# Loading the values of a pair of attention heads with seven DMA issues in place of ten

## The chip, the cores and the metric

The kernel runs on one core of a Trainium2 chip. The metric is the device time of one execution in microseconds (us). Before the change it is 474.31 us, the median of 3 runs (473.28 to 474.96).

## What is computed

The program is one sliding-window attention with a few always visible first keys (sinks), followed by two feed-forward stages.

```python
scores = q @ k.T / sqrt(64)                  # 2 batches x 8 heads x 768 positions, head size 64
keep = (key < 4) | (0 <= query - key < 128)  # 4 sinks, window of 128
a = softmax(where(keep, scores, -1e9))
x = a @ v                                    # heads side by side: 1536 tokens x 512
x = relu(x @ w_in)**2 @ w_out                # 512 -> 2048 -> 512
h = x @ w2_in                                # 512 -> 1024
out = (layernorm(h * softmax(h)) * g_ln) @ w2_out
```

All arrays are float32. The arrays are laid out on the host; `v` is stored as heads x 128 rows x 7 chunks x 64, where chunk 6 holds copies of the first sixteen value rows.

## The kernel before

The work of every engine is written out by hand; engines meet only at semaphores.

**Attention** takes the sixteen heads as eight pairs. The two heads of a pair lie on the two halves of the partitions for the scores. A pair's 768 queries are six blocks of 128, taken in three steps (m = 0, 1, 2) of two blocks. TensorE does for each step, in the order of the loop in `banded_attention` of the tensor block (L1520 to L1539): `turn_units` (L1470), which transposes the probabilities of two blocks; `weigh` (L1492), which multiplies an earlier step's probabilities with values; `score_group` (L1432), which makes the scores of a step four steps ahead. VectorE adds the mask and takes the row minimum (`mask_group`, L990), inverts the row sums (`invert`, L1010), and copies half of what was transposed (`copy_turned`, L1019). ScalarE takes the exponentials (`exp_block`, L641), copies the other half (L652) and takes `x` out (`x_high`, L658). GpSimd scales the probabilities (`scale_block`, L581). After pair 5, ScalarE and VectorE each put the first two pieces of the next stage's weights in between (`w_in_first`, L695 and L1112).

**Values.** `v_sb` holds the values of a pair as they lie in 128-key chunks, `v_mix` tiles that are put together from half a chunk and sixteen sink rows, in two forms e = 0 and 1. Both have two buffers, b = p % 2. The rows of `v_mix` that no load writes are set to zero once by GpSimd (L560), and SyncE waits for that (`mix_zero`) in the first two pairs.

**Loads.** All loads are issued by SyncE, one after another, and there is one queue. The order at the start is: the first pair's queries and keys in four parts (`load_first_qk`), the second pair's (`load_qk(1)`), the values of pairs 0 and 1 (`load_v`, ten issues each: two for `v_sb` at L443, and for each head four for `v_mix` at L448 to L451), the gain (L466), and then, once the path is chosen (L501), `banded_loads` (L477):

```python
sp.wait_ge(scores_done, NP)
load_qk(2)
for p in range(2, PAIRS):
    if p < LAST:
        sp.wait_ge(scores_done, NP * p)
        load_qk(p + 1)
    sp.wait_ge(pv_done, 2 * (p - 1))
    load_v(p)
    if p in W1_AT:                     # {3: 1, 5: 2}
        load_w1(W1_AT[p])
```

So the queries and keys of pair 2 may be loaded when the scores of pair 0 are done (NP = 5 signals of `scores_done`), and are issued only after the value loads of pairs 0 and 1. Each DMA adds 16 to `v_in[b]`, and TensorE waits in `weigh(p, 0)` for 16 * V_LOADS per pair in that buffer. `score_group(p, 0)` waits for `qk_in[b]`.

**The feed-forward stages** follow on TensorE without a pause between them; their weights are loaded by the same queue.

Of the kernel before, what the change touches and what calls it, by code (L numbers as in the profile page):

```python
# [8 lines left out]
P = 128  # L9
NBH = BATCH * HEADS  # L10
PAIRS = NBH // 2
QB = SEQ // P
# [8 lines left out]
HQ = P // 2  # L21
ROW_BAND = P + HQ + SINK_CAP
TAIL = ROW_BAND - P
# [32 lines left out]
def build(nc, q_t, k_t, v, limits_in_dram, w1_in, w1_out, w2_in, w2_out, g_ln, out):  # L56
# [50 lines left out]
    v_sb = att.take("v_sb", [P, 2, 2, QB, HEAD_DIM])  # L107
    keep_sinks = att.take("keep_sinks", [P, SINK_CAP])
    v_mix = att.take("v_mix", [P, 2, 2, 2, LATE, HEAD_DIM])
# [192 lines left out]
    def sem(name):  # L302
        return nc.alloc_semaphore(name)
# [4 lines left out]
    v_in = [sem("v_in_even"), sem("v_in_odd")]  # L308
# [10 lines left out]
    mix_zero = sem("mix_zero")  # L319
# [80 lines left out]
    def wait(eng, semaphore, count):  # L400

        if isinstance(count, int) and count <= 0:
            return
        eng.wait_ge(semaphore, count)

    QK_LOADS = 2
    V_LOADS = 2 + 2 * 4
    WARM_UPS = 6

    def wait_projected(eng, n):  # L410
# [18 lines left out]
    with block as block:  # L429

        @block.sync
        def _(sp):
# [6 lines left out]

            def load_v(p):  # L440
                b = p % 2
                for u in range(2):
                    sp.dma_start(v_sb[:, b, u, :, :], v[2 * p + u, :, 0:QB, :]).then_inc(v_in[b], 16)  # L443
                if p < 2:
                    sp.wait_ge(mix_zero, 1)
                for u in range(2):
                    sinks = v[2 * p + u, 0:SINK_ROWS, QB, :].rearrange("(i s) d -> s i d", i=LATE)
                    sp.dma_start(v_mix[P - TAIL:HQ, b, u, 0, :, :], sinks).then_inc(v_in[b], 16)  # L448
                    sp.dma_start(v_mix[HQ:P, b, u, 0, :, :], v[2 * p + u, 0:HQ, 2:QB, :]).then_inc(v_in[b], 16)
                    sp.dma_start(v_mix[0:HQ, b, u, 1, :, :], v[2 * p + u, HQ:P, 1:QB - 1, :]).then_inc(v_in[b], 16)  # L450
                    sp.dma_start(v_mix[HQ:TAIL, b, u, 1, :, :], sinks).then_inc(v_in[b], 16)  # L451

            def load_first_qk():

# [7 lines left out]
            load_first_qk()  # L462
            load_qk(1)
            load_v(0)
            load_v(1)
            sp.dma_start(gain[:, :], g_ln).then_inc(gain_in, 16)  # L466

# [9 lines left out]
            def banded_loads():  # L477
# [9 lines that stand above are left out]
                    if p in W1_AT:  # L487
                        load_w1(W1_AT[p])
                for part in range(len(W1_AT) + 1, W1_EARLY + 1):
                    load_w1(part)  # L490
# [57 lines left out]
        def _(pool):  # L548
# [8 lines left out]
                               base=0, pattern=[[-1, P]], channel_multiplier=1).then_inc(pool_const, 1)  # L557

            pool.wait_ge(pool_const, 4)
            pool.memset(v_mix[:, :, :, :, :, :].rearrange("p b u e i d -> p (b u e i d)"), 0.0).then_inc(mix_zero, 1)  # L560

            def band_mask(mask, kept):

# [394 lines left out]
        def _(dve):  # L958
# [266 lines left out]
            def e_sum(q, n):  # L1225

                prod, part, _, _ = SUM_OF[n]
                if n == 2:
                    dve.wait_ge(e_snap_done, SNAPS * (q + 1))
                    first = e_snap(3)  # L1230
                else:
                    dve.wait_ge(e_prod, NPROD * q + prod + 1)
                    dve.wait_ge(e_snap_done, SNAPS * q + part + 1)
                    first = ps[:, E_BANK[q % 2][prod], :]
                dve.tensor_tensor(e_snap(E_HOME[n]), first, e_snap(part), ALU.add).then_inc(e_sum_done, 1)  # L1235
# [192 lines left out]
        def _(pe):  # L1428
# [63 lines left out]
            def weigh(p, m):  # L1492

                b = p % 2
                if m == 0:
                    pe.wait_ge(v_in[b], 16 * V_LOADS * (p // 2 + 1))
                    wait(pe, x_lo_done, 2 * p - 1)
                if m == 2:
                    wait(pe, x_lo_done, 2 * p)
                pe.wait_ge(pt_low, NG * p + m + 1)  # L1500
                pe.wait_ge(pt_high, NG * p + m + 1)
                own = lambda j: lambda u: v_sb[:, b, u, j, :]
                mix = lambda e, i: lambda u: v_mix[:, b, u, e, i - 2, :]
                i = 2 * m
                if m == 0:
                    parts = [(own(0), 0, 0, 0, 2 * P), (own(1), 2, 0, P, P)]
                else:
                    parts = [(own(i - 1), 3, 1, 0, HQ), (own(i), 0, 0, HQ, P), (own(i + 1), 3, 0, 3 * HQ, HQ),
                             (mix(0, i), 1, 1, 0, HQ), (mix(1, i), 1, 0, HQ, HQ), (mix(0, i + 1), 2, 1, P, HQ), (mix(1, i + 1), 2, 0, 3 * HQ, HQ)]
                for n, (values, k, s, at, size) in enumerate(parts):  # L1510
                    col = P * i + at
                    for u in range(2):
                        chunk = (3 if m == 0 else 4) * u + k
                        moving = pt_sb[:, m, :, :, :].rearrange("p c s q -> p (c s q)")[:, P * chunk + HQ * s:P * chunk + HQ * s + size]
                        last = mm(ps[HEAD_DIM * u:HEAD_DIM * (u + 1), X_BANK + col // XW, col % XW:col % XW + size], values(u), moving,  # L1515
                                  start=(m != 1 and n == 0), stop=(m > 0 and n == len(parts) - 1), skip_group_check=True)
                if m > 0:
                    last.then_inc(pv_done, 1)

            def banded_attention():  # L1520
                for k in range(NG):
                    score_group(0, k)
                score_group(1, 0)
                for p in range(PAIRS):
                    for m in range(NG):
                        turn_units(p, m)
                        if m == 0 and p > 0:
                            weigh(p - 1, 2)
                        if m > 0:
                            weigh(p, m - 1)  # L1530
                        ahead = NG * p + m + NG + 1
                        if ahead < MACROS:
                            score_group(ahead // NG, ahead % NG)
                        if p == LAST and m > 0:
                            if m == 1:
                                pe.wait_ge(masked, QB * PAIRS)
                            hidden(0, 0, 0, range(2 * m - 2, 2 * m))
                weigh(LAST, 2)
                hidden(0, 1, 1)  # L1539

            def general_block(pp, b, u, i):
# [10 lines left out]
                last.then_inc(gen_turned, 1)  # L1552
                pe.wait_ge(v_in[b], 16 * V_LOADS * (pp + 1))
                pe.wait_ge(gen_pt_done, n + 1)
# [233 lines left out]
```

## Time and profile before

| | us |
|---|---|
| median of 3 runs | 474.31 (473.28 to 474.96) |
| the profiled execution's own time | 471.6 |
| its span on the core | 469.8 |
| TensorE busy (all matmuls) | 456.6, 97% of the span |
| VectorE, ScalarE, GpSimd busy | 325.8, 293.2, 86.4 |
| data moved by DMA | 36.94 MB |

The profile is of one execution. Its span runs from the first to the last instruction; its own time has 1.8 us more around it. Times in the rows further below count from the start of the span. A row of the timeline or of the chain begins with its start and its length in us. PE is TensorE, PEld its weight load, DVE is VectorE, ACT ScalarE, POOL GpSimd, and SPq the queue of SyncE, which issues the DMAs. In brackets stands the idle time of the engine before the row, and what ended it; "issue" there means that nothing in the profile explains it. The recorded matmuls of the scores are two for each one of the program.

### The profile page before, as it was taken

How to read it: one execution, taken by the hardware profiler on the slowest of the kernel's cores; microseconds unless marked ns; L12 is line 12 of the kernel's file. 1: busy time of each engine (PE TensorE's matmuls, PEld its weight loads, DVE VectorE, ACT ScalarE, POOL GpSimd, SP SyncE). 2: the span in 40 equal slices, each digit the busy share in tenths (PEclk: the TensorE clock that was granted, in tenths of full speed). 3: DMA queues.
4: the chain of work that ended last, by engine and by line, in shares of the span. 5: the costliest groups of instructions: out<-in, count | busy, mean ns of one | idle time of the engine just before them, and what ended most of it. 6: DMA issues, size and time to landing. Idle time of an engine off the chain costs nothing.

```text
span 469.8 us, 8577 instructions
## 1 busy us (share of the span) xinstructions
PE 456.6 (97%) x3250; PEld 373.8 (80%) x3250; DVE 325.8 (69%) x790; ACT 293.2 (62%) x624; POOL 86.4 (18%) x95
## 2 busy tenths in 40 slices
PE   6899989999999999999999999999999999999997
PEld 4688767888888878888888888888887888888885
DVE  6798875546687667665866558997669595857471
ACT  3899986556675556766667578764374746545441
POOL 4756554013441000000000200134203030000000
PEclk9999999999999999999999999999999999999999
DMA  6557566563001101011010162330000101000011
GB/s 218 182 160 256 174 231 201 191 227 122 1 0 45 45 0 46 23 46 45 23 46 22 46 221 70 114 90 23 0 0 1 45 1 45 24 23 24 23 46 45
DMA packets 20218, 36.94 MB, mean 79 GB/s; under 512 B 4944, under 2 KB 9296, under 8 KB 20048
## 3 DMA queue, kind: packets, MB, share of 16 engines
q1 hardware_dynamic: 20176, 36.39, 23.7%
q8 instruction: 25, 0.41, 0.4%
q14 instruction: 17, 0.14, 0.1%
HBM read 33.23 MB, written 3.15 MB: 77 GB/s over the span
## 4 chain that ended last, share of the span: by engine, by line
PE 88%; SPq 3%; DVE 3%; ACT 3%; issue 1%; DMA 1%
PE ps L1591 28%; PE ps L1641 16%; PE ps L1667 13%; PE ps L1615 10%; PE ps L1573 9%; PE ps L1450 4%; PE ps L1515 4%; PE ps L1468 3%; PE ps L1650 2%; DMA k_sb<-in_k_t 1%; ACT probs L647 1%; SPq L450 1%; DVE expo L1362 1%; SPq L451 1%; DVE y_lo_even L1154 0%
## 5 line engine op out<-in xcount | busy, mean ns | idle before, releaser
L1591 PE MATMUL ps<-act_hi,w_out_hi 128*128 128x512 f32 x192 | 74.7, 389 | 0.0
L1591 PE MATMUL ps<-act_hi,w_out_lo 128*128 128x512 f32 x192 | 74.7, 389 | 0.0
L1591 PE MATMUL ps<-act_lo,w_out_hi 128*128 128x512 f32 x192 | 74.7, 389 | 0.0
L647 ACT ACTIVATE probs<-probs,neg_max 128x208 f32<-128x208 f32 (+2 forms) x96 | 43.2, 454 | 7.4 <-DVE neg_max L1004 7.4
L585 POOL TENSOR_TENSOR probs<-probs,row_inv 128x416 f32<-128x416 f32 (+2 forms) x48 | 40.5, 865 | 29.1 <-DVE row_inv L1017 29.1
L793 ACT ACTIVATE e_snaps_home<-e_snaps_home 128x512 f32<-128x512 f32 x32 | 20.1, 628 | 35.4 <-DVE e_snaps_home L1235 35.4
L1591 PEld LDWEIGHTS ps<-act_hi,w_out_hi 128*128 128x128 f32 x192 | 36.0, 188 | 7.5
L1591 PEld LDWEIGHTS ps<-act_lo,w_out_hi 128*128 128x128 f32 x192 | 36.0, 188 | 7.5
L1591 PEld LDWEIGHTS ps<-act_hi,w_out_lo 128*128 128x128 f32 x192 | 36.0, 188 | 7.5
L1667 PE MATMUL ps<-w_out_hi,ln_hi 128*128 128x512 f32 x96 | 38.3, 399 | 0.1
L1667 PE MATMUL ps<-w_out_hi,ln_lo_sb 128*128 128x512 f32 x96 | 37.5, 391 | 0.0
L1667 PE MATMUL ps<-w_out_lo,ln_hi 128*128 128x512 f32 x96 | 37.4, 389 | 0.0
L1450 PE MATMUL ps<-k_sb,q_sb 64*64 64x128 f32 (+4 forms) x640 | 31.1, 302 | 5.5 <-DMA k_sb<-in_k_t 2.5
L1450 PEld LDWEIGHTS ps<-k_sb,q_sb 64*64 64x64 f32 x640 | 21.2, 145 | 11.7 <-DVE neg_max L1004 4.2
L898 ACT ACTIVATE expo<-neg_h,ff_negmax 128x1024 f32<-128x1024 f32 x12 | 13.8, 1153 | 24.0 <-DVE ff_negmax L1347 24.0
L1340 DVE CUSTOM_DVE_ANT_0 neg_h<-ps,snaps 128x512 f32<-128x512 f32 x18 | 12.2, 684 | 21.1 <-PE ps L1615 21.1
L1119 DVE CAST act_hi<-act_sq 128x512 fp32r<-128x512 f32 x16 | 6.8, 428 | 28.2 <-ACT act_sq L707 25.3
L613 POOL TENSOR_TENSOR w_out_lo<-w_out_raw,w_out_hi 128x512 fp32r<-128x512 f32 x8 | 17.3, 2158 | 47.4 <-ACT w_out_hi L750 47.4
L1573 PE MATMUL ps<-x_hi,w_in_hi 128*128 128x512 f32 x64 | 25.2, 394 | 0.0
L1573 PE MATMUL ps<-x_lo,w_in_hi 128*128 128x512 f32 x64 | 24.9, 390 | 0.0
L1573 PE MATMUL ps<-x_hi,w_in_lo 128*128 128x512 f32 x64 | 24.9, 389 | 0.0
L702 ACT ACTIVATE ps<-ps 128x512 f32<-128x512 f32 x16 | 9.3, 582 | 23.4 <-PE ps L1573 23.4
(190 smaller groups left out, 1153.5 us busy)
## 6 DMA issues: line engine op xcount, KB each, us to landing
w_out_ring<-in_w_out SPq DMA_DIRECT2D x32, 256.0 KB, 2.7
w_in_raw<-in_w_in SPq DMA_DIRECT2D x12, 512.0 KB, 3.7
w_out_raw<-in_w_out SPq DMA_DIRECT2D x8, 512.0 KB, 4.6
v_sb<-in_v SPq DMA_DIRECT2D x16, 192.0 KB, 2.9
out<-out_sb SPq DMA_DIRECT2D x12, 256.0 KB, 2.0
k_sb<-in_k_t SPq DMA_DIRECT2D x7, 408.0 KB, 5.8
q_sb<-in_q_t SPq DMA_DIRECT2D x7, 384.0 KB, 3.9
v_mix<-in_v SPq DMA_DIRECT2D x32, 64.0 KB, 2.6
```

The source lines that it names most:

```text
L585: pool.tensor_tensor(rows, rows, inv, ALU.mult).then_inc(probs_ready, 1)
L613: pool.tensor_tensor(w2_out_lo[:, f, :], w2_out_raw[:, f, :], w2_out_hi[:, f, :], ALU.subtract).then_inc(w2_ready, 1)
L647: last = nc.scalar.activation(probs[:, b, u, cols], probs[:, b, u, cols], ACT.Exp, scale=-1.0, bias=neg_max[:, b, u, i:i + 1], accum_out=r ...
L793: nc.scalar.activation(part, part, ACT.Relu).then_inc(e_relu_done, 1)
L1450: last = mm(ps[HQ * h:HQ * (h + 1), score_bank(g, u), start:start + size], q_sb[rows, b, i * P + HQ * h:i * P + HQ * (h + 1)], keys[:, key ...
L1468: return nc.tensor.transpose(ps[:, PT_BANK + h, HQ * c:HQ * (c + 1)], columns[half, :], identity[half, half])
L1515: last = mm(ps[HEAD_DIM * u:HEAD_DIM * (u + 1), X_BANK + col // XW, col % XW:col % XW + size], values(u), moving, start=(m != 1 and n == 0 ...
L1573: last = mm(ps[:, H_BANK + u, :], w[:, u, c, :], x[:, c, t * TILE1:(t + 1) * TILE1], start=(c == 0 and m == 0), stop=(c == DC - 1 and m == 2))
L1591: last = mm(ps[:, Y_BANK[t] + c, :], w[slot][:, c * P:(c + 1) * P], a[slot], start=(first and m == 0), stop=(final and m == 2), skip_group ...
L1615: last = mm(ps[:, PROD_BANK[n], :], y[:, c, :], w[:, c, :], start=(FRESH[n] and c == 0 and m == 0), stop=(c == 1 and m == 2), skip_group_c ...
L1641: last = mm(ps[:, E_BANK[q % 2][n], :], w[:, c, :], x[:, c, :], start=(FRESH[n] and c == 0 and m == 0), stop=(c == 1 and m == 2), skip_gro ...
L1667: last = mm(ps[:, O_BANK + u, :], a, w[:, f, :], start=(f == 0 and m == 0), stop=(f == FC2 - 1 and m == 2))
```

## The change

The two heads' values are loaded with one DMA in place of two, and so are the two halves of `v_mix` that come from value chunks; the sink rows keep their DMA for each head and form. The head index and the form index of `v_mix` change places, so that the two heads' rows lie side by side in a partition. The halves now come ahead of the sinks. A pair has seven issues in place of ten.

```diff
-    V_LOADS = 2 + 2 * 4
+    V_LOADS = 1 + 2 + 2 * 2
...
             def load_v(p):
                 b = p % 2
-                for u in range(2):
-                    sp.dma_start(v_sb[:, b, u, :, :], v[2 * p + u, :, 0:QB, :]).then_inc(v_in[b], 16)
+                both = v[2 * p:2 * p + 2, :, :, :].rearrange("a p c d -> p a c d")
+                sp.dma_start(v_sb[:, b, :, :, :], both[:, :, 0:QB, :]).then_inc(v_in[b], 16)
                 if p < 2:
                     sp.wait_ge(mix_zero, 1)
+                sp.dma_start(v_mix[HQ:P, b, 0, :, :, :], both[0:HQ, :, 2:QB, :]).then_inc(v_in[b], 16)
+                sp.dma_start(v_mix[0:HQ, b, 1, :, :, :], both[HQ:P, :, 1:QB - 1, :]).then_inc(v_in[b], 16)
                 for u in range(2):
                     sinks = v[2 * p + u, 0:SINK_ROWS, QB, :].rearrange("(i s) d -> s i d", i=LATE)
-                    sp.dma_start(v_mix[P - TAIL:HQ, b, u, 0, :, :], sinks).then_inc(v_in[b], 16)
-                    sp.dma_start(v_mix[HQ:P, b, u, 0, :, :], v[2 * p + u, 0:HQ, 2:QB, :]).then_inc(v_in[b], 16)
-                    sp.dma_start(v_mix[0:HQ, b, u, 1, :, :], v[2 * p + u, HQ:P, 1:QB - 1, :]).then_inc(v_in[b], 16)
-                    sp.dma_start(v_mix[HQ:TAIL, b, u, 1, :, :], sinks).then_inc(v_in[b], 16)
+                    sp.dma_start(v_mix[P - TAIL:HQ, b, 0, u, :, :], sinks).then_inc(v_in[b], 16)
+                    sp.dma_start(v_mix[HQ:TAIL, b, 1, u, :, :], sinks).then_inc(v_in[b], 16)
...
-            pool.memset(v_mix[:, :, :, :, :, :].rearrange("p b u e i d -> p (b u e i d)"), 0.0).then_inc(mix_zero, 1)
+            pool.memset(v_mix[:, :, :, :, :, :].rearrange("p b e u i d -> p (b e u i d)"), 0.0).then_inc(mix_zero, 1)
...
-                mix = lambda e, i: lambda u: v_mix[:, b, u, e, i - 2, :]
+                mix = lambda e, i: lambda u: v_mix[:, b, e, u, i - 2, :]
```

## Rows read from the trace of the kernel before

**Rows 1.** The windows view: stretch, its length, each engine's busy time, TensorE clock, DMA share.

```profile
22.00:62.00 40.00, 39.56 (x918) 31.88 (x920) 34.06 (x173) 36.75 (x141) 23.76 (x29) 1.00 0.65 216
62.00:77.00 15.00, 11.51 (x272) 9.29 (x267) 10.65 (x44) 12.32 (x43) 7.86 (x10) 1.00 0.59 180
84.00:345.00 261.00, 260.60 (x1149) 215.20 (x1149) 181.03 (x293) 163.04 (x279) 32.57 (x24) 1.00 0.20 65
```

**Rows 2.** Waits of TensorE over the span: total us, times, longest.

```profile
PE ps L1450 <- DMA k_sb<-in_k_t: 2.5, 2, 1.6
```

**Rows 3.** The timeline of TensorE in attention.

```profile
20.41 0.64 PE L1515 MATMUL ps<-pt_sb,v_mix 128*64 128x64 f32 x16
21.97 0.88 PE L1450 MATMUL ps<-k_sb,q_sb 64*64 64x128 f32 x16 [0.92 <-DMA k_sb<-in_k_t]
...
34.26 0.87 PE L1515 MATMUL ps<-pt_sb,v_sb 128*64 128x256 f32 x8
...
62.25 0.64 PE L1515 MATMUL ps<-pt_sb,v_mix 128*64 128x64 f32 x16
64.50 0.88 PE L1450 MATMUL ps<-k_sb,q_sb 64*64 64x128 f32 x16 [1.61 <-DMA k_sb<-in_k_t]
...
67.75 0.95 PE L1450 MATMUL ps<-k_sb,q_sb 64*64 64x128 f32 x24 [0.27 <-DVE neg_max L1004]
```

**Rows 4.** The timeline of SyncE's queue: start, length, line.

```profile
4.04 0.91 SPq L443 DMA_DIRECT2D v_sb<-in_v  x2
...
11.20 0.47 SPq L449 DMA_DIRECT2D v_mix<-in_v  x1
11.71 0.60 SPq L450 DMA_DIRECT2D v_mix<-in_v  x1
12.35 0.58 SPq L451 DMA_DIRECT2D v_mix<-in_v  x1
...
17.47 0.35 SPq L437 DMA_DIRECT2D q_sb<-in_q_t  x1
...
30.25 0.58 SPq L451 DMA_DIRECT2D v_mix<-in_v  x1
...
49.28 1.10 SPq L443 DMA_DIRECT2D v_sb<-in_v  x2
...
57.56 0.43 SPq L438 DMA_DIRECT2D k_sb<-in_k_t  x1
```

**Rows 5.** The timeline of VectorE and of GpSimd in the first 14 us.

```profile
13.03 0.38 DVE L1004 CUSTOM_DVE_ANT_0 probs<-ps,mask_late 128x208 f32<-128x208 f32 x1 [0.86 <-PE ps L1450]
...
2.13 1.80 POOL L560 MEMSET v_mix<- 128x2048 f32 x1
```

**Rows 6.** The chain that ended last: start, length, what.

```profile
17.86 4.07 DMA k_sb<-in_k_t
...
61.86 0.60 ACT pt_sb L656
...
64.74 0.53 ACT w_in_hi L693
...
65.29 1.29 DVE w_in_lo L1110 x2
```

**Rows 7.** Issues by line over the whole span: ns shortest/median/longest, first and last start.

```profile
L443 SPq DMA_DIRECT2D v_sb<-in_v x16: 327/432/470, 4.0 to 67.4; - x16
...
L524 SPq DMA_DIRECT2D w_in_raw<-in_w_in x4: 368/430/471, 271.3 to 277.1; - x4
```

**Rows 8.** DMA issues: KB each and us to landing (pairs 2 and 7, and all).

```profile
v_mix<-in_v SPq DMA_DIRECT2D x1, 16.0 KB, 3.4
...
k_sb<-in_k_t SPq DMA_DIRECT2D x1, 408.0 KB, 6.9
...
v_sb<-in_v SPq DMA_DIRECT2D x16, 192.0 KB, 2.9
q_sb<-in_q_t SPq DMA_DIRECT2D x7, 384.0 KB, 3.9
```

## The prediction

> **What bounds the kernel now.** I read the stretches first. In the long stage from 84 to 345 us TensorE is busy for 260.60 of 261.00 us, and DMA engines for a fifth of the time [rows 1]. No value load runs there, so the change can only hand it an earlier start. In attention, from 22 to 62 us, TensorE is busy for 39.56 of 40.00 us; the stretch after it, 62 to 77, is the loose one, with 11.51 of 15.00 [rows 1]. An issue saved inside the full stretch is therefore worth nothing by itself. It counts only where TensorE stands still for a load, and the table of waits has that: two waits for keys, 2.5 us together, the longer one 1.6 [rows 2]. No wait for `v_sb` or `v_mix` is in that table, so the value loads themselves are in time. What they can do is hold up the keys behind them in the queue. The timeline places the two waits: 0.92 us before the scores of pair 2 at 21.97, and 1.61 us before those of pair 7 at 64.50 [rows 3].
>
> The chain tells which of them matters. The first lies on it: the keys of pair 2 take 4.07 us from their issue at 17.86 [rows 6], and the chain leads back from there through the value issues, up to the query load at 17.47, which comes behind them [rows 4]. The second does not: from 61.86 on the chain runs over ScalarE (the copy of transposed probabilities, exponentials, the weight piece at 64.74) and VectorE (the weight piece at 65.29) [rows 6], and comes back to TensorE at 67.75, where TensorE waits 0.27 us for VectorE's row minimum [rows 3].
>
> **Issues saved.** The start of one issue to the start of the next is what an issue costs the queue. For `v_sb` two take 0.91 us, so the second costs half of it, 0.455, and a gap of 0.04 (11.20 + 0.47 to 11.71): 0.50. One L449 costs 11.71 - 11.20 = 0.51, one L450 12.35 - 11.71 = 0.64 [rows 4]. If a merged load is issued at the price of one, a pair saves 0.50 + 0.51 + 0.64 = 1.65 us, and pairs 0 and 1 together 3.3 us. The trace has no merged value load. The low bound of the saving is that a merged load costs its two parts and only the gaps go: 3 gaps x 0.04 x 2 pairs = 0.24 us. That it could cost more is the last rival. I take the high end, because of the nearest row in shape: L524 loads two separate runs into each of 128 partitions, 512 KB, in a single issue of 430 ns, against 432 ns for the plain `v_sb` load of 192 KB [rows 7]. The same row, one record for each call, shows that such a three-level pattern stays one issue, so seven for ten holds.
>
> **Keys of pair 2, on the path.** The query load at 17.47 also waits for the scores of pair 0. VectorE begins to mask the last of them at 13.03 [rows 5], so that wait is over by then and the queue alone makes the load late, by 4.4 us. Saving 3.3 us puts it at 14.2, still after 13.03, so all of the saving counts. Its keys then land at 14.2 + (17.86 + 4.07 - 17.47) = 18.6. TensorE is done with the step ahead at 20.41 + 0.64 = 21.05 [rows 3], so 2.4 us of cover are left. The longest landing of a key load in these rows is 6.9 us [rows 8], which would give 14.2 + 0.39 + 6.9 = 21.5, that is 0.45 us of the 0.92 still there. The whole 0.92 goes if the queue saves at least 0.92 of the 3.3, even if the merged issues are a good deal dearer than I take them. More than 0.92 can't be had here, since the engine then works without a gap.
>
> Does the 0.92 us survive to the end? From 22 to 62 us TensorE has 0.44 us of idle time in all [rows 1], so it runs at its own pace, and its consumers and the loads that wait for its steps (`scores_done`, `pv_done`) move with it. ScalarE, 36.75 of the 40 us busy [rows 1], is the next in line, and 0.92 us is less than its 3.25 us of slack. At 61.86 the chain passes to ScalarE from TensorE's own transposes, so that moves by 0.92 too, and from 84 us on TensorE passes it through. Gain: 0.92 us.
>
> **Keys of pair 7, off the path.** The value load of pair 5 starts at 49.28, the weights of part 2 follow, and then the keys at 57.56, which land 6.9 us later [rows 4, 8]. With 1.65 us of issues gone, and 0.92 from before, keys land about when TensorE wants them, at 62.25 + 0.64 = 62.89 [rows 3] less 0.92. The wait of 1.61 us disappears. What is late next is VectorE: it does its weight piece at 65.29, after ScalarE's, and only then the row minimum that TensorE waits for at 67.75 [rows 3, 6]; neither needs these keys. So TensorE's wait of 0.27 us there grows to 0.27 + 1.61 = 1.88 us. Gain: nothing.
>
> **Other edits, at nothing.** The halves now come behind the first `v_sb` issue, and so does the wait for the zeroed tile, at about 4.04 + 0.50 = 4.54; the fill ends at 2.13 + 1.80 = 3.93 [rows 4, 5], 0.6 us of cover. The fill has the same size. The swapped indices change addresses; a weight load of 64 values per partition stays contiguous. Bytes and runs moved are the same. A merged load may land later: 192 KB take 2.9 us, a query load of 384 KB 3.9 [rows 8]. It is issued first of its pair, and the last sinks close the set: in pair 2 issued at 30.25, landing 3.4 us later at 33.65, against the first use at 34.26 [rows 3, 4, 8]. That cover of 0.6 us grows by 1.65, as the last issue comes sooner. Later pairs, and the weights of the next stage, are issued earlier too.
>
> **The sum** against the profiled execution: 471.6 - 0.92 = 470.7 us (span 468.9). The profiled one lies 2.7 us below the median of the runs; the same step from the median gives 474.31 - 0.92 = 473.4 us.
>
> By the Trainium skill ("DMA: Bandwidth & Descriptors", section "Issuing engines are not separate DMA queues") the time to initiate a DMA is usually small relative to the DMA itself, which would make a cut in issues worth next to nothing. The trace disagrees in this kernel: ten issues of a pair take over 5 us of the queue, more than the 2.9 us in which one of the loads lands [rows 4, 8].
>
> **Rivals.**
>
> *Issues are no cheaper.* The merged loads cost what their parts did, because a merged load covers twice the rows. For it: L449 and L450 have the same shape and differ by 0.13 us [rows 4], so an issue has no single price. Against it: L524 [rows 7]. Then 0.24 us is saved: 474.31 - 0.24 = 474.1. Here the rule of the skill would be right, for another reason.
>
> *Both waits count.* The wait of 1.61 us is given back as well, if the work on ScalarE and VectorE after 61.86 shrinks once TensorE's transposes and the value products come sooner. For it: it is the longest wait for a load [rows 2]. Against it: the chain passes by it. 474.31 - 0.92 - 1.61 = 471.8.
>
> *Slower: a merged issue is dearer than the two it replaces.* The place is the start, where the query load at 17.47 stands behind six merged issues and every microsecond that it is later adds to TensorE's 0.92. It decides from the point where three merged issues take longer than the six they replace, 2 x (0.50 + 0.51 + 0.64) = 3.3 us a pair. Were each merged issue as dear as three old ones, a pair would take 4.95, 1.65 us more; pairs 0 and 1 together 3.3 us, all of it on TensorE: 474.31 + 3.3 = 477.6. Against it stands L524 once more.
>
> **How the numbers follow.** A measurement of this kernel can tell about 0.3%, 1.42 us, from no change. My forecast has a chance of 0.65, issues no cheaper 0.16, both waits 0.13, slower 0.06. The forecast's own gain, 0.92, lies inside the 1.42; as the three runs lie up to 1.0 us from their median, about a fifth of it (0.13) may show up beyond: faster 0.13 + 0.13 = 0.26. Slower is 0.06 and 0.02 of scatter from the first rival: 0.08. The rest, 0.66, is no change. The range goes from the rival with both waits, 471.8, to the one with nothing saved and some scatter, 474.7; it leaves out the slower one and the far scatter.
>
> **What would show it.** In the changed profile: seven issues a pair, merged ones at 0.43 to 0.6 us each; the query load of pair 2 at about 14.2 us; no wait for keys before the scores of pair 2, which start at 21.05; the scores of pair 7 without a wait, and instead a wait of some 1.9 us for VectorE's row minimum shortly after; the stage of 261 us unchanged, and begun 0.9 us earlier. I am wrong if the merged issues take near 1 us, if a wait for `v_in` appears before the value products, or if the step at 61.86 does not move.

## The result and the profile after

| | before | after |
|---|---|---|
| median of 20 executions each, us | 473.49 (471.29 to 478.43) | 471.10 (469.52 to 472.35) |
| ratio, with its 95% interval | | 0.9944 (0.9927 to 0.9962) |
| the profiled execution, us | 471.6 | 470.8 |

The change makes the kernel faster by 0.56%, 473.49 x 0.0056 = 2.65 us, with an interval from 1.8 to 3.5 us. The ratio is the recorded estimate and not the quotient of the two medians, which would give 0.9949 and 2.39 us. Ratios here and below leave out the few executions that lie more than 1.5% above the fastest of their kernel. I had forecast 0.92 us and called "no change" the likeliest; 471.1 lies 0.7 us below my range. Yet the two profiled executions differ by only 0.8 us, nearly the forecast. So the mechanism in the two profiles is the forecast one, and the size is not. The table has the hint: the executions before spread over 7.1 us, those after over 2.8, and the profiled one before stands 0.3 us above the fastest of the twenty.

The windows of the kernel after, by stretch, with the columns of [rows 1]:

```profile
22.00:62.00 40.00, 39.42 (x924) 32.04 (x920) 34.74 (x175) 37.47 (x143) 24.33 (x30) 1.00 0.74 230
62.00:77.00 15.00, 11.84 (x255) 9.11 (x253) 10.59 (x43) 11.95 (x42) 7.94 (x10) 1.00 0.47 134
84.00:345.00 261.00, 260.61 (x1149) 215.29 (x1148) 180.29 (x292) 162.92 (x278) 32.59 (x24) 1.00 0.20 65
```

The long stage is as full as before: nothing of the change is in it. The queue of SyncE after:

```profile
4.03 0.44 SPq L443 DMA_DIRECT2D v_sb<-in_v  x1
4.51 0.73 SPq L446 DMA_DIRECT2D v_mix<-in_v  x1
5.29 0.62 SPq L447 DMA_DIRECT2D v_mix<-in_v  x1
5.94 0.59 SPq L450 DMA_DIRECT2D v_mix<-in_v  x1
6.58 0.42 SPq L451 DMA_DIRECT2D v_mix<-in_v  x1
...
13.22 0.35 SPq L437 DMA_DIRECT2D q_sb<-in_q_t  x1
```

The query load of pair 2 comes at 13.22 us, where I had 14.2 and the kernel before 17.47 [rows 4]. The issues by line over the span show the prices (ns shortest, median, longest):

```profile
L446 SPq DMA_DIRECT2D v_mix<-in_v x8: 607/908/1657, 4.5 to 66.0; - x8
L443 SPq DMA_DIRECT2D v_sb<-in_v x8: 379/379/437, 4.0 to 65.5; - x8
L447 SPq DMA_DIRECT2D v_mix<-in_v x8: 602/612/681, 5.3 to 67.7; - x8
```

The merged `v_sb` load is no dearer than the plain one of [rows 7]. The merged halves cost 0.61 us undisturbed, against 0.47 and 0.60 of one plain half [rows 4]. Yet the median of L446 is 0.91 us: it took 1.08 to 1.66 us in four of the later pairs, beyond the 1 us that I had named as a sign of being wrong. In pairs 0 and 1, from which I counted the saving, it took 0.73 and 0.61 us. The timeline of TensorE after:

```profile
20.40 0.64 PE L1515 MATMUL ps<-pt_sb,v_mix 128*64 128x64 f32 x16
20.97 0.88 PE L1450 MATMUL ps<-k_sb,q_sb 64*64 64x128 f32 x16
...
62.12 0.88 PE L1450 MATMUL ps<-k_sb,q_sb 64*64 64x128 f32 x16
...
66.90 0.95 PE L1450 MATMUL ps<-k_sb,q_sb 64*64 64x128 f32 x24 [0.88 <-DVE neg_max L1004]
```

Both waits for keys of [rows 3] are gone. The scores of pair 2 follow without a gap, and before 66.90 TensorE waits for VectorE's row minimum instead, as forecast, though for 0.88 us and not 1.88. A gap of 0.61 us before 64.60, which the profile puts down to nothing, takes up another part. The chain after passes the same points as in [rows 6], 0.85 us earlier:

```profile
61.01 0.60 ACT pt_sb L656
...
64.44 1.29 DVE w_in_lo L1110 x2
```

### The profile page after: what moved, and what is told of

Its sections match the earlier page's. It is cut to its first block, busy times and chain, and to the rows that moved or that the text cites. A ratio compares the mean times of both kernels' runs of the same rounds, so it can differ in the third digit from the quotient of the medians.

```text
span 469.0 us, 8553 instructions
## 1 busy us (share of the span) xinstructions
PE 457.1 (97%) x3250; PEld 374.1 (80%) x3250; DVE 325.6 (69%) x790; ACT 292.9 (62%) x624; POOL 86.5 (18%) x95
## 4 chain that ended last, share of the span: by engine, by line
PE 91%; DVE 4%; ACT 3%; issue 1%; POOL 0%; POOLq 0%
PE ps L1591 28%; PE ps L1641 16%; PE ps L1667 13%; PE ps L1615 10%; PE ps L1573 9%; PE ps L1450 6%; PE ps L1515 4%; PE ps L1468 3%; PE ps L1650 2%; DVE probs L1004 1%; ACT probs L647 1%; DVE expo L1362 1%; DVE y_lo_even L1154 0%; DVE keep_a L962 0%; DVE neg_h L1340 0%
## 5 line engine op out<-in xcount | busy, mean ns | idle before, releaser
L1591 PE MATMUL ps<-act_hi,w_out_hi 128*128 128x512 f32 x192 | 74.7, 389 | 0.0
L1591 PE MATMUL ps<-act_hi,w_out_lo 128*128 128x512 f32 x192 | 74.7, 389 | 0.0
L1591 PE MATMUL ps<-act_lo,w_out_hi 128*128 128x512 f32 x192 | 74.7, 389 | 0.0
L1591 PEld LDWEIGHTS ps<-act_hi,w_out_lo 128*128 128x128 f32 x192 | 36.0, 188 | 7.5
L1591 PEld LDWEIGHTS ps<-act_lo,w_out_hi 128*128 128x128 f32 x192 | 36.1, 188 | 7.5
L1591 PEld LDWEIGHTS ps<-act_hi,w_out_hi 128*128 128x128 f32 x192 | 36.0, 188 | 7.4
```

The lines of the kernel that those rows point to most:

```text
L1591: last = mm(ps[:, Y_BANK[t] + c, :], w[slot][:, c * P:(c + 1) * P], a[slot], start=(first and m == 0), stop=(final and m == 2), skip_group ...
```

## The experiments

The question is why twenty executions gain 2.65 us where two profiles show 0.8. One profile is one execution, so each kernel below also gives one more draw. Three readings run through the tables: the start of the scores of each pair's first block, the wait before it, and the first projection matmul (L1591), where the long stage has begun. From that matmul to the end of the span it is 380.3 to 380.4 us in all fourteen profiles (469.8 - 89.39 before, 469.0 - 88.59 after, 477.5 - 97.14 in the slowest). Everything that differs happens before it. Each ratio in the tables is to executions of the kernel before on the same chip, with medians of 472.86, 472.83 and 473.78 us in the three groups.

### Which part of the change, and the kernel before once more

Four kernels on one chip: before unchanged; merged loads in pairs 0 and 1 alone; in pairs 2 to 7 alone; the new layout with ten issues.

```diff
 def load_v(p):
+    merged = p < 2        # second kernel;  p >= 2 in the third;  False in the fourth
...
-    pe.wait_ge(v_in[b], 16 * V_LOADS * (p // 2 + 1))
+    pe.wait_ge(v_in[b], 16 * (7 + 10 * (p // 2)))    # 10 + 7 and 10 + 10 in the other two
```

Before, unchanged:

> The kernel before, unchanged. Its 20 times spread from 471.3 to 478.4 us, the changed kernel's from 469.5 to 472.4, so the profiled execution of before (471.6) may be a lucky one. Start theory (the keys of pair 2 wait behind the first twenty value issues, and in most executions longer than the 0.92 us shown): ratio 1.000, within 0.003, and in this second profile a wait for keys before the scores of pair 2 of 1 to 4 us, with its time above 471.6 by as much. Later theory (keys or values of pairs 3 to 7 are late in other executions): the wait before pair 2 again near 0.9, but a wait for a load somewhere after 25 us that the first profile does not have. Third theory (the extra spread comes from outside attention): the stretch after 84 us is longer than in the first profile.

Merged in pairs 0 and 1:

> Merged loads in pairs 0 and 1 alone, ten issues as before in pairs 2 to 7. Start theory: the whole effect, a ratio of 0.994 to 0.996, and no wait for keys before pair 2; the wait for keys of pair 7 stays, without cost. Later theory: only the 0.92 us of the first profile, a ratio of 0.998, and a spread of times as wide as that of before.

Merged in pairs 2 to 7:

> Merged loads in pairs 2 to 7 alone, ten issues as before in pairs 0 and 1. Start theory: no effect, a ratio of 0.999 to 1.001; the wait before pair 2 stays, that before pair 7 goes and turns into a wait for the row minimum. Later theory: the rest of the effect, a ratio of 0.996 to 0.997, and a spread as narrow as that of the changed kernel.

Layout alone:

> The new order of the indices of v_mix with all ten issues a pair, in the old order. Start and later theory: no effect, 0.999 to 1.001. Only if the place of the values in the partition mattered to TensorE or to the landing would it be below 0.998.

| kernel | median, us | ratio to before (95%) |
|---|---|---|
| before unchanged | 473.32 | 1.0012 (0.9986 to 1.0038) |
| merged in pairs 0 and 1 | 471.30 | 0.9967 (0.9939 to 0.9994) |
| merged in pairs 2 to 7 | 472.00 | 0.9986 (0.9963 to 1.0010) |
| layout alone | 473.46 | 1.0014 (0.9979 to 1.0050) |

The layout by itself gives nothing that can be measured, though its four longest executions take 477.1 to 479.0 us, where one of 35 of the kernel before lies above 477; no profile shows why. By the ratios the first two pairs carry the larger share and the later ones a smaller one whose interval includes none; the two intervals overlap, and neither theory's ratios came out. What the effect is made of, the second profile of the unchanged kernel shows (474.7 us). Its timeline of TensorE:

```profile
22.83 1.56 PE L1450 MATMUL ps<-k_sb,q_sb 64*64 64x128 f32 x16 [1.92 <-DMA k_sb<-in_k_t]
49.93 0.88 PE L1450 MATMUL ps<-k_sb,q_sb 64*64 64x128 f32 x16 [1.51 <-DMA k_sb<-in_k_t]
68.08 0.88 PE L1450 MATMUL ps<-k_sb,q_sb 64*64 64x128 f32 x16 [2.05 <-DMA k_sb<-in_k_t]
```

There are three waits where the first profile has two, and the two that both have are longer here. The sixteen matmuls at 22.83 take 1.56 us in place of 0.88. The windows of the same execution (TensorE's granted clock is the third figure from the end) tell why:

```profile
22.00:24.00 2.00, 1.17 (x16) 0.73 (x16) 0.00 (x0) 0.76 (x4) 0.02 (x1) 0.70 0.94 334
24.00:26.00 2.00, 2.00 (x28) 1.57 (x26) 1.54 (x9) 0.74 (x3) 0.00 (x0) 0.50 0.20 79
26.00:28.00 2.00, 2.00 (x56) 1.70 (x54) 1.72 (x8) 1.70 (x9) 1.38 (x2) 0.95 0.09 21
```

Behind the wait TensorE runs at 0.50 of its clock, the lower of its two levels, 1.2 GHz in place of 2.4, and does 28 matmuls in 2 us where it does 56 at nearly full speed. Undisturbed, the scores of pair 3 start 8.02 us after those of pair 2 (28.99 - 20.97 after); here they start at 32.31, 9.48 later. The half clock costs 1.46 us on top of the wait. The Trainium skill ("TensorE: Matmul & The Clock Gate", "Part 1: The HAM clock gate") has the clock follow how busy TensorE has recently been; these rows agree, with the fall behind a wait. I had not weighed that page, since the first profile showed 1.00 throughout.

Why each wait was longer, the queue of the same execution shows:

```profile
13.27 1.86 SPq L448 DMA_DIRECT2D v_mix<-in_v  x1
...
18.36 0.35 SPq L437 DMA_DIRECT2D q_sb<-in_q_t  x1
```

and its chain:

```profile
42.65 7.23 DMA k_sb<-in_k_t
...
61.06 6.98 DMA k_sb<-in_k_t
```

One issue took 1.86 us in place of 0.43, and the query load of pair 2 came 0.9 us later than in [rows 4]. The first profile has one like it, L450 at 13.96 us, which took 1.43 us in place of 0.60, so this accounts for 0.6 of the 0.9. The keys of pair 5, behind the values of pair 3 and a weight part of 1 MB, landed 7.2 us after their issue. In the first profile that load was issued early enough to be in time; nothing there shows how narrowly. And the load for pair 7, off the chain before, is on it here: its wait has outgrown the 1.88 us for which the row minimum would have held TensorE anyway.

Merging in pairs 0 and 1 alone left the wait of pair 7 (TensorE's timeline, then the windows):

```profile
63.77 1.56 PE L1459 MATMUL ps<-k_sb,q_sb 64*64 64x128 f32 x16 [2.26 <-DMA k_sb<-in_k_t]
```

```profile
64.00:66.00 2.00, 2.00 (x28) 1.21 (x24) 1.81 (x7) 0.40 (x1) 0.00 (x0) 0.50 0.24 60
66.00:68.00 2.00, 2.00 (x33) 1.79 (x30) 1.89 (x8) 1.26 (x5) 0.43 (x1) 0.50 0.00 0
```

There too the clock is at half, and the first projection matmul comes at 90.50, 1.9 us behind the changed kernel's 88.59, although the scores of pair 2 had come on time at 20.64. So "off the path, gain: nothing" does not hold in this execution. With merging in the later pairs alone the wait of pair 2 stayed, and the half clock behind it (pair 3 at 32.18, 9.56 us after pair 2):

```profile
22.62 0.88 PE L1459 MATMUL ps<-k_sb,q_sb 64*64 64x128 f32 x16 [1.59 <-DMA k_sb<-in_k_t]
```

### The same waits taken away without one issue fewer

If the waits for keys are the cause, the order in the queue alone must do what the change does. Two edits of the kernel before, ten issues a pair, and a third kernel with both; a fourth puts the second edit on the changed kernel.

```diff
             load_v(0)
-            load_v(1)
...
                 load_qk(2)
+                load_v(1)             # first edit: keys of pair 2 ahead of values of pair 1
                 for p in range(2, PAIRS):
...
                         load_qk(p + 1)
+                    if p - 1 in W1_AT:    # second edit: weights behind the keys of pairs 5 and 7
+                        load_w1(W1_AT[p - 1])
                     sp.wait_ge(pv_done, 2 * (p - 1))
                     load_v(p)
-                    if p in W1_AT:
-                        load_w1(W1_AT[p])
```

First edit:

> The kernel before, ten issues a pair, with the values of pair 1 issued behind the queries and keys of pair 2 instead of ahead of them. Waits theory (what the change saves is TensorE's waits for keys that stand behind value loads in the queue, at pairs 2, 5 and 7, and the stretch at half clock that follows the longer ones): no wait for keys at pair 2, those of pairs 5 and 7 stay; ratio 0.996 to 0.998, as with merged loads in the first two pairs. Issue theory (fewer issues are faster by themselves): 0.999 to 1.001.

Second edit:

> The kernel before, ten issues a pair, with each early weight part (1 MB) issued behind the next queries and keys (of pairs 5 and 7) instead of ahead of them. Waits theory: the wait at pair 2 stays, those at pairs 5 and 7 go or become short; ratio 0.996 to 0.999. Issue theory: 0.999 to 1.001.

Both:

> Both orders together, still ten issues a pair. Waits theory: no wait for keys left, a ratio of 0.993 to 0.996 and a spread of times as narrow as that of the changed kernel, so the whole effect of the change without one issue fewer. Issue theory: 0.999 to 1.001.

Second edit on the changed kernel:

> The changed kernel with the weight parts behind the keys of pairs 5 and 7. Waits theory: the changed kernel has no wait for keys left in its profile, so this adds little, 0.993 to 0.995, at most 0.1% below the change. If keys of pair 5 or 7 are still late in some executions of the change, it comes out 0.2% or more below it.

| kernel | median, us | ratio to before (95%) |
|---|---|---|
| keys of pair 2 first | 471.44 | 0.9971 (0.9952 to 0.9990) |
| weights behind keys | 473.04 | 1.0012 (0.9988 to 1.0037) |
| both orders | 470.98 | 0.9963 (0.9948 to 0.9978) |
| changed kernel, weights behind keys | 471.49 | 0.9959 (0.9940 to 0.9979) |

With ten issues a pair and both orders the kernel is faster by nearly as much as with seven on the same chip, though both ratios fall just short of what I expected. So issues have no cost of their own that these intervals can tell: they cost because keys stand behind them. With the first edit the two later waits stay, as expected:

```profile
46.56 0.88 PE L1451 MATMUL ps<-k_sb,q_sb 64*64 64x128 f32 x16 [1.46 <-DMA k_sb<-in_k_t]
...
64.53 0.88 PE L1451 MATMUL ps<-k_sb,q_sb 64*64 64x128 f32 x16 [1.85 <-DMA k_sb<-in_k_t]
```

The second edit alone missed what I expected of it. Its timeline of TensorE and a window:

```profile
22.07 0.88 PE L1450 MATMUL ps<-k_sb,q_sb 64*64 64x128 f32 x16 [1.30 <-DMA k_sb<-in_k_t]
...
67.65 0.95 PE L1450 MATMUL ps<-k_sb,q_sb 64*64 64x128 f32 x24 [1.67 <-DVE neg_max L1004]
```

```profile
70.00:76.00 6.00, 6.00 (x108) 4.67 (x110) 3.47 (x19) 4.35 (x16) 3.50 (x5) 0.76 0.62 194
```

The keys of pairs 5 and 7 are in time, but the wait for pair 7 has only changed its name, to the row minimum, as the prediction had it for the change; and behind that wait too the clock fell, to 0.76 on average over 6 us. A gap of TensorE that is filled at one end and reopened at the other still carries that risk. That this is why the edit gains nothing is read from one profile and not shown for the twelve executions. On the changed kernel the second edit adds nothing that can be measured, and its profile has the same wait, with slower scores right behind it and a clock of 0.64 from 66 to 70 us:

```profile
66.99 1.56 PE L1450 MATMUL ps<-k_sb,q_sb 64*64 64x128 f32 x24 [1.67 <-DVE neg_max L1004]
```

Its first projection matmul comes at 89.65, 1.06 us behind the changed kernel's 88.59.

### The wait put back

Into the changed kernel I put extra small loads between the gain and the keys of pair 2, and ran the change and both orders again on the same chip.

```diff
             sp.dma_start(gain[:, :], g_ln).then_inc(gain_in, 16)
+            for n in range(9):            # 13 in the second kernel
+                sp.dma_start(spare[:, n, :], g_ln).then_inc(spare_in, 16)
```

Nine:

> The changed kernel with nine extra 4 KB issues behind the gain, 0.47 us each, so that the query load of pair 2 comes at 13.2 + 9 x 0.47 = 17.5 us as in the kernel before. Waits theory: a wait of about 0.9 us (0.5 to 1.9) for keys at pair 2 and none at pairs 5 and 7; 1 to 2 us above the changed kernel, a ratio of 0.996 to 0.998. Where the wait is short, no clock below 1.00 behind it. Rival (the later pairs carry the effect): no slower than the changed kernel.

Thirteen:

> The same with thirteen extra issues: query load at about 19.3 us, a wait of 2.5 to 3 us at pair 2. If the wait alone costs, 2.5 to 3 us above the changed kernel, a ratio of 1.000 to 1.001. If TensorE also runs at half clock for some 3 to 6 us behind a wait as long as this, 4 to 6 us above it, a ratio of 1.003 to 1.007, and the profile shows a granted clock near 0.5 in the windows after 24 us.

The change again:

> The changed kernel once more, on the same chip and beside the same runs of before as the others. Ratio 0.993 to 0.996. Its profile: no wait for keys before pairs 2, 5 and 7.

Both orders again:

> Ten issues a pair in both new orders once more, beside the changed kernel. Waits theory: within 0.1% of the changed kernel. If fewer issues save something of their own, 0.2% or more above it.

| kernel | median, us | ratio to before (95%) |
|---|---|---|
| nine extra issues | 475.13 | 1.0029 (1.0001 to 1.0057) |
| thirteen extra issues | 477.98 | 1.0086 (1.0055 to 1.0117) |
| the change again | 470.60 | 0.9937 (0.9916 to 0.9959) |
| both orders again | 471.25 | 0.9945 (0.9920 to 0.9970) |

The change repeats, and the both-orders kernel stands beside it within the intervals. Eight of the nine extra issues took 0.43 us as meant and one took 1.60 (of thirteen, one took 1.48), so the query load came at 18.87 us with nine of them, not 17.5, and the wait was longer than I meant it to be. With nine, timeline and windows:

```profile
23.27 0.88 PE L1454 MATMUL ps<-k_sb,q_sb 64*64 64x128 f32 x16 [2.23 <-DMA k_sb<-in_k_t]
...
66.31 0.88 PE L1454 MATMUL ps<-k_sb,q_sb 64*64 64x128 f32 x16 [1.05 <-DMA k_sb<-in_k_t]
```

```profile
24.00:26.00 2.00, 2.00 (x40) 1.85 (x38) 1.78 (x10) 1.26 (x5) 0.00 (x0) 0.69 0.45 180
26.00:28.00 2.00, 2.00 (x38) 1.67 (x36) 1.69 (x8) 1.36 (x5) 1.61 (x2) 0.50 0.18 38
```

With thirteen:

```profile
26.35 1.56 PE L1454 MATMUL ps<-k_sb,q_sb 64*64 64x128 f32 x16 [5.29 <-DMA k_sb<-in_k_t]
...
73.98 0.95 PE L1454 MATMUL ps<-k_sb,q_sb 64*64 64x128 f32 x24 [1.88 <-DVE neg_max L1008]
```

```profile
28.00:30.00 2.00, 2.00 (x32) 1.88 (x34) 1.97 (x12) 1.22 (x5) 0.00 (x0) 0.50 0.03 13
...
76.00:84.00 8.00, 7.00 (x127) 5.45 (x124) 5.22 (x25) 5.92 (x21) 4.26 (x6) 0.80 0.65 205
```

Nine issues cost 475.13 - 470.60 = 4.5 us over the change on the same chip. In the two profiles the first projection matmul comes 3.8 us later (91.75 against 87.94). The wait of 2.23 us, and the half clock behind it, which adds 1.54 (the scores of pair 3 come 9.56 us after those of pair 2), make up 3.77. Against my expectation the keys of pair 7 are late too, by 1.05 us; that shows no cost, as the wait for the row minimum is down to 0.83 us there from 1.60 in the change again. Thirteen cost 7.4 us by the medians. Their profiled execution, 479.3 us, is the slowest of its nine, and its first projection matmul, at 97.14, comes 9.2 us behind the change again. Of these, 5.29 are the wait and 10.27 - 8.02 = 2.25 the half clock (pair 3 at 36.62), 7.5 together. Another 1.5 come behind the wait of 1.88 us for the row minimum, where the clock was 0.80 from 76 to 84 us. So in both profiles the price of keys that come late is the wait and the half clock behind it, and the agreement of 7.5 with the medians' 7.4 is partly chance.

The change again has hardly a wait for keys left:

```profile
45.02 0.88 PE L1450 MATMUL ps<-k_sb,q_sb 64*64 64x128 f32 x16 [0.17 <-DMA k_sb<-in_k_t]
...
66.26 0.95 PE L1450 MATMUL ps<-k_sb,q_sb 64*64 64x128 f32 x24 [1.60 <-DVE neg_max L1004]
```

Half clock is not always a loss. In this execution the granted clock was 0.51 from 8 to 14 us, while the scores of the first two pairs were made. The scores of pair 2 still start at 20.71 us, and the span of 468.3 us is the shortest of the fourteen.

## Why the prediction was wrong

**The term that failed is the 0.92 us for the keys of pair 2.** The mechanism was the right one: the order of the queue alone takes the waits away, and extra issues bring them back. Its size was taken from a single execution. Five profiles have the old loads in pairs 0 and 1 and the old order: their waits are 0.92, 1.92, 1.59, 0.87 and 1.30 us, and in two of them half clock follows for another 1.5 us. Their scores of pair 3 start at 29.98, 32.31, 32.18, 29.95 and 30.08, on average 30.90; in the seven profiles where pair 2's keys are early and nothing was added, between 28.66 and 29.01, on average 28.86. As a mean of these few profiles the term is 2.0 us, not 0.92, with 1.1 the least and 3.5 the most. The runs with merging in pairs 0 and 1 alone agree: 0.0033 of 472.86 is 1.6 us, with an interval from 0.3 to 2.9. The evidence was before me: I noted that the profiled execution lies 2.7 us below the median of the runs, and carried the step over unchanged. An execution at the fast end of a wide spread is one in which the waits were short.

**The base of the range was off as well.** I counted from the median of three executions, 474.31 us; the twenty of the same kernel have 473.49, 0.82 less. From there the low end of my range would be 471.0 and not 471.8, and 471.1 would lie inside. So that the time fell below the range is the base's doing as much as the term's; that the gain is 2.65 and not 0.92 us is not.

**"Keys of pair 7: gain, nothing" holds only up to 1.88 us.** In the profiled execution 1.61 us were covered; in the second profile of the same kernel, and in those with the layout alone and with merging in the first two pairs, the waits are 2.05, 2.20 and 2.26 us, the first without and the others with half clock behind them. The rival that both waits count was nearest in time, 471.8, and right in part. That its 0.92 + 1.61 = 2.53 us come so near to 2.65 is luck: the profiles put some 2.0 us at pair 2, and what they show for pair 7 is not 1.61.

**The keys of pair 5 had no term.** I let "the loads that wait for its steps" move along with TensorE. The load of pair 5 came in time in the first profile, and 1.51 and 1.46 us late in two others with the same ten issues and the weights ahead of it. How much of the 2.65 us belongs to pairs 5 and 7 the runs do not settle: the first two pairs alone give 0.0033, the later ones 0.0014 with an interval that includes none.

**The half clock was in no sentence**, as no row of the first profile shows it. Over all executions whose clock was recorded, on whatever chip: of 113 of the kernel before, 28 had a mean granted clock of 0.999 or 1.000, with a median of 471.9 us; the other 85 have 473.8. Of 32 of the changed kernel it is 17 with 470.8 and 15 with 471.2. At full clock the change gains 1.1 us, not far from the forecast; the rest is in the executions with half clock somewhere, which are fewer after and cost less. This sorts executions and does not price the half clock: the mean does not say where the clock was low, which in the profile of the change again was at 8 to 14 us, at no visible cost, and in the kernel before the executions with half clock can also be those with the longer waits.

**What came as forecast:** the saving in the queue (17.47 to 13.22 us, 4.25; I had 3.3); the merged `v_sb` issue at the price of one; no wait that the profile puts down to a value load; the fill ahead of the first write; the wait that turns into one for the row minimum; the long stage untouched. Most of the 0.95 us beyond my 3.3 is one issue of pair 1 that took 1.43 us before in place of 0.60. That is no accident of one execution: all five profiles with the old loads and order have such an issue, 1.37 to 1.86 us long, begun between 13.0 and 14.0 us, when the changed kernel has only the query and key loads of pair 2 left to issue. The rival that merged issues are no cheaper fell with the 0.38 us of `v_sb`. The slower rival fell too, though the halves at 0.61 us were above my price. The Trainium skill ("DMA: Bandwidth & Descriptors", "Issuing engines are not separate DMA queues") says that the time to initiate a DMA is usually small relative to the DMA itself. For one load the trace agrees, 0.43 us of issue against 2.9 us to landing [rows 7, 8]; my prediction set ten issues against one landing, which is no test of it. What the rule does not price is the line: the issues of a queue add up, and the change is worth 0.6% for the keys that stand behind them.

## What to carry to other kernels

A wait for a load in one profile is one draw from a wide distribution: where the runs spread over 1.5% and the profiled one is near the fastest, expect longer waits in most others, and a load that is only just in time there is late elsewhere. Price a wait of TensorE with the half clock that may follow it. And look at what stands ahead of an urgent load in its queue: moving two small groups of loads gave here, within the intervals, what merging them gave.

## What the runs showed of the hardware

- Granted clock fell to 0.50 behind waits of 1.59 to 5.29 us, and stayed at 1.00 behind others of 2.05 and 1.85 us, so the length of a wait alone does not decide it. In two profiles (the change again, and weights behind keys alone) it was also at 0.50 to 0.51 from 8 to 14 us. The cost behind the keys of pair 2 was 1.46, 1.54, 1.54 and 2.25 us in four profiles.
- Single issues on SyncE's queue took 1.0 to 1.9 us in place of 0.43 to 0.6, on other loads from execution to execution (L448 for 1.86 us at 13.27 in the second profile of before). The first that took over 1.1 us began at 13.0 to 14.4 us in eleven profiles, whatever was being issued. The other three, all with merged loads in every pair, had only the query and key loads of pair 2 at that time, and these took the usual 0.35 to 0.43 us. What holds the issues up is not settled.
- An issue of a sink load, the same transfer each time, cost 0.59 us (L450) right behind a load of a half and 0.42 to 0.44 (L450 again) behind another sink load, in the kernel after. There an issue's price went with what was issued before it.
